# Loading K and Q in connected pairs of rows, feeding the first dummy products from a ready constant, and moving small steps in a channel-attention and two-MLP kernel

**Profiler page.** How to read it: one execution, slowest core, us unless ns; L and a number is a source line. 1 busy time by engine, 2 the same in 40 slices (tenths; PEclk the granted TensorE clock), 3 DMA queues, 4 the chain that set the end, 5 groups by cost and what they waited for, 6 DMA issues and landing times.

```text
span 1036.8 us, 13694 instructions
## 1 busy us (share of the span) xinstructions
PE 1032.3 (100%) x4590; PEld 860.9 (83%) x4590; DVE 787.2 (76%) x1241; ACT 728.5 (70%) x1278; POOL 0.9 (0%) x8
## 2 busy tenths in 40 slices
PE   9999999999999999999999999999999999999998
PEld 8878888888888888888888888888888888888887
DVE  6999877667667667668888978877877877876765
ACT  6797787677667667667877757666757657666654
POOL 0000000000000000000000000000000000000000
PEclk9999999999999999999999999999999999999999
DMA  9910020110101101102131101001011010000101
GB/s 356 328 42 0 2 82 1 41 41 1 41 1 41 39 1 41 61 0 68 46 102 43 48 1 41 21 22 41 1 42 41 1 38 28 14 1 1 41 1 39
DMA packets 21862, 46.63 MB, mean 45 GB/s; under 512 B 1824, under 2 KB 10912, under 8 KB 21792
## 3 DMA queue, kind: packets, MB, share of 16 engines
q1 hardware_dynamic: 21360, 45.10, 12.3%
q10 hardware_dynamic: 432, 0.66, 0.2%
HBM read 33.29 MB, written 12.45 MB: 44 GB/s over the span
## 4 chain that ended last, share of the span: by engine, by line
PE 99%; ACT 0%; issue 0%; POOL 0%; ACTq 0%; POOLq 0%
PE sums L948 17%; PE sums L947 17%; PE sums L949 17%; PE bank_x L922 8%; PE bank_x L923 8%; PE bank_x L924 8%; PE bank_y L923 4%; PE bank_y L924 4%; PE bank_y L922 4%; PE sums L856 4%; PE bank_z L922 2%; PE bank_z L924 2%; PE bank_z L923 2%; PE bank_x L875 0%; PE sums L870 0%; PE sums L865 0%
## 5 line engine op out<-in xcount | busy, mean ns | idle before, releaser
L707 DVE SCALAR_TENSOR_TENSOR g_lo<-work,g_hi 128x512 fp32r<-128x512 f32 (+1 forms) x384 | 261.5, 682 | 52.0 <-ACT g_hi L436 46.3
L948 PE MATMUL sums<-g_lo,wo_hi 128*128 128x512 f32 (+1 forms) x768 | 297.6, 387 | 0.0
L947 PE MATMUL sums<-g_hi,wo_hi 128*128 128x512 f32 (+1 forms) x768 | 297.5, 387 | 0.0
L949 PE MATMUL sums<-g_hi,wo_lo 128*128 128x512 f32 (+1 forms) x768 | 297.2, 387 | 0.0
L423 ACT ACTIVATE work<-work 128x512 f32<-128x512 f32 (+1 forms) x192 | 120.0, 625 | 226.4 <-DVE work L680 180.2
L436 ACT ACTIVATE g_hi<-work 128x512 fp32r<-128x512 f32 (+1 forms) x384 | 235.6, 625 | 23.8 <-DVE work L700 13.4
L949 PEld LDWEIGHTS sums<-g_hi,wo_lo 128*128 128x128 f32 x768 | 144.2, 188 | 28.5
L947 PEld LDWEIGHTS sums<-g_hi,wo_hi 128*128 128x128 f32 x768 | 144.2, 188 | 28.5 <-DVE g_lo L707 0.3
L948 PEld LDWEIGHTS sums<-g_lo,wo_hi 128*128 128x128 f32 x768 | 144.2, 188 | 28.0
L680 DVE TENSOR_TENSOR work<-bank_x,work 128x512 f32<-128x512 f32 (+1 forms) x96 | 65.1, 678 | 79.0 <-PE bank_x L924 45.1
L700 DVE SCALAR_TENSOR_TENSOR work<-work 128x512 f32<-128x512 f32 x144 | 98.2, 682 | 11.0 <-ACT work L423 2.1
(11 more groups left out here) (147 smaller groups left out, 1356.2 us busy)
## 6 DMA issues: line engine op xcount, KB each, us to landing
work<-vT SPq DMA_DIRECT2D x5, 1024.0 KB, 5.2
yT<-work SPq DMA_DIRECT2D x10, 512.0 KB, 2.9
work<-yT SPq DMA_DIRECT2D x5, 1024.0 KB, 5.2
outT<-work SPq DMA_DIRECT2D x10, 512.0 KB, 2.6
early<-k SPq DMA_DIRECT2D x8, 512.0 KB, 12.2
early<-q SPq DMA_DIRECT2D x8, 512.0 KB, 13.9
work<-w_in SPq DMA_DIRECT2D x4, 512.0 KB, 11.5
early<-w_out SPq DMA_DIRECT2D x4, 512.0 KB, 12.1
```

The costliest lines, as they stand in the source:

```text
L707: nc.vector.scalar_tensor_tensor(out=g_lo[:, kk, 0:w], in0=gate_t[:, kk, 0:w], scalar=(1.0 if n < HALF_N else 1.0 / 6.0), in1=g_hi[:, kk, ...
L947: nc.tensor.matmul(out, w_hi, a_hi, start=first, stop=False)
L948: nc.tensor.matmul(out, w_hi, a_lo, start=False, stop=False)
L949: ins = nc.tensor.matmul(out, w_lo, a_hi, start=False, stop=final)
```

**Starting point.**

- device time, median of 3: 1038.36 us (1038.21 to 1038.97)
- profiled execution: its own time: 1038.66 us
- profiled execution: span: 1036.8 us
- TensorE (PE) busy: 1032.3 us (100%)
- VectorE (DVE) busy: 787.2 us (76%)
- ScalarE (ACT) busy: 728.5 us (70%)
- chain that ended last: PE 99%
- DMA moved: 46.63 MB, mean 45 GB/s

**Task.**

```python
qn = q / (norm(q, axis=1) + 1e-06)          # q, k, v: 1 x 6080 x 256, norms over the tokens
kn = k / (norm(k, axis=1) + 1e-06)
a = softmax(kn.transpose(0, 2, 1) @ qn / tau)   # 256 x 256
x = v @ a                                    # 6080 x 256
h = x @ moe_w_in
x = maximum(h, 0) ** 2 @ moe_w_out
h = x @ moe2_w_in
out = (h * clip(h + 3, 0, 6) / 6) @ moe2_w_out
```

**Patch.** K and Q are loaded two rows at a time in all chunks but the last, and the tokens of such a pair are one connected block of memory (before, partition p held the tokens 47p to 47p+46, and only the first three chunks came in pairs). The dummies take the constant that the preamble of the program fills, and there are seven instead of eight. The sums of the norms, the broadcast and the first transpose come two rows sooner. At the layer change, w_in's part 14 is prepared at step 49 instead of 47, and w_out's parts 13 and 14 at steps 50 and 52 instead of 47 and 50, with the loads in that order.

```diff
-    NORM_AT, QINV_AT, TRANSPOSE_AT = 3, 8, 14
+    NORM_AT, QINV_AT, TRANSPOSE_AT = 1, 6, 12
-    PAIRED = 3
-    WARM = 8
+    PAIRED = LAST
+    REST_BEHIND = 3
+    WARM = 7
...
-    FORMS_AT = {**{n: 2 + n for n in range(2, 6)}, **{41 + g: STEPS + g for g in range(STEPS - 1)}, 51: 2 * STEPS - 1}
-    WO_AT = {2: (3,), 3: (4, 5), 4: (6, 7), **{42 + g: (STEPS + g,) for g in range(STEPS - 2)},
-             50: (2 * STEPS - 2,), 53: (2 * STEPS - 1,)}
+    FORMS_AT = {**{n: 2 + n for n in range(2, 6)}, **{41 + g: STEPS + g for g in range(STEPS - 2)}, 49: 2 * STEPS - 2, 51: 2 * STEPS - 1}
+    WO_AT = {2: (3,), 3: (4, 5), 4: (6, 7), **{42 + g: (STEPS + g,) for g in range(STEPS - 3)},
+             50: (2 * STEPS - 3,), 52: (2 * STEPS - 2,), 53: (2 * STEPS - 1,)}
...
+    def token_block(src, c, r, rows):
+        first = (c * GROUP + r) * P
+        return src[first:first + rows * P, :].rearrange("(p r) c -> p r c", p=P)
...
             def load_rows(c, r, rows, side, loaded):
-                src = (k_rows, q_rows)[side]
                 sp.dma_start(chunks[c][:, side, r:r + rows, :],
-                             src[:, c * GROUP + r:c * GROUP + r + rows, :]).then_inc(loaded, 16)
+                             token_block((k, q)[side], c, r, rows)).then_inc(loaded, 16)
...
-            for c in range(PAIRED, KQ_LOADS):
-                rows = GROUP if c < LAST else LAST_ROWS - 1
-                for side in range(2):
-                    load_rows(c, 0, rows, side, chunk_loaded[c])
-                if c == PAIRED:
+                if c == REST_BEHIND:
                     for side, src in ((0, k), (1, q)):
                         sp.dma_start(chunks[LAST][0:REST, side, LAST_ROWS, :], src[ROWS * P:TOKENS, :]).then_inc(rest_loaded, 16)
+            for side in range(2):
+                load_rows(LAST, 0, LAST_ROWS - 1, side, head_loaded)
...
                 if s == PAIRS:
                     load_wi2(6)
-                    load_wo2(6)
-                    load_wi2(7)
                 if s > 0:
                     store(s - 1)
                 if s == PAIRS:
+                    load_wi2(7)
+                    load_wo2(6)
                     load_wo2(7)
...
-            pe.wait_ge(consts_ready, 1)
+            one = nc.const_aps.tensor(1.0, (P, P))
             for i in range(WARM):
-                nc.tensor.matmul(bank_x[1][:, 0:P], ones[:, :], ones[:, :], start=True, stop=True)
+                nc.tensor.matmul(bank_x[1][:, 0:P], one, one, start=True, stop=True)
             for c in range(SPLIT):
                 for r in range(GROUP):
-                    if c >= PAIRED:
-                        pe.wait_ge(chunk_loaded[c], 32)
-                    elif r % 2 == 0:
+                    if r % 2 == 0:
                         pe.wait_ge(pair_loaded[c][r // 2], 32)
```

More of the change, by code:

```diff
@@ L157, in channel_attention_mlps @@
         last_loaded = sem("last_loaded")
-        chunk_loaded = [sem(f"chunk_loaded{i}") for i in range(KQ_LOADS)]
+        head_loaded = sem("head_loaded")
         wi1_loaded = [sem(f"wi1_loaded{i}") for i in range(STEPS // 2)]
@@ L225, in _ @@
         def _(sp):
-            k_rows = k[0:ROWS * P, :].rearrange("(p r) c -> p r c", p=P)
-            q_rows = q[0:ROWS * P, :].rearrange("(p r) c -> p r c", p=P)
             def load_rows(c, r, rows, side, loaded):
-                src = (k_rows, q_rows)[side]
                 sp.dma_start(chunks[c][:, side, r:r + rows, :],
-                             src[:, c * GROUP + r:c * GROUP + r + rows, :]).then_inc(loaded, 16)
+                             token_block((k, q)[side], c, r, rows)).then_inc(loaded, 16)
             def load_x(s):
@@ L445, in take_sums @@
                 nc.scalar.activation(out_t[:, m, t * W:t * W + w], sums[m][t][:, 0:w], ACT.Copy).then_inc(out_ready, 1)
-            q_rows = q[0:ROWS * P, :].rearrange("(p r) c -> p r c", p=P)
             for i in range(GROUP // 2):
-                rows = slice(2 * i, 2 * i + 2)
-                act.dma_start(chunks[0][:, 1, rows, :], q_rows[:, rows, :]).then_inc(pair_loaded[0][i], 16)
+                act.dma_start(chunks[0][:, 1, 2 * i:2 * i + 2, :], token_block(q, 0, 2 * i, 2)).then_inc(pair_loaded[0][i], 16)
             act.wait_ge(table_t_set, 1)
@@ L467, in _ @@
                     continue
-                act.wait_ge(pair_loaded[c][r // 2] if c < PAIRED else chunk_loaded[c], 32)
+                act.wait_ge(pair_loaded[c][r // 2] if c < PAIRED else head_loaded, 32)
                 to = to.rearrange("p (s r) c -> p s r c", s=2)
@@ L887, in _ @@
             for c, r in split_rows:
-                if r == 0:
-                    pe.wait_ge(chunk_loaded[c], 32)
+                if r % 2 == 0 and c < LAST:
+                    pe.wait_ge(pair_loaded[c][r // 2], 32)
+                if (c, r) == (LAST, 0):
+                    pe.wait_ge(head_loaded, 32)
                 if (c, r) == (LAST, LAST_ROWS - 1):
```

**Predicted.** The prediction took TensorE as the bound nearly everywhere, busy for 1032.3 of 1036.8 us. Its gains, 0.1 + 0.2 + 0.4 + 0.1 = 0.8 us, gave 1037.6 us, range 1036.2 to 1038.9.

**Effect.** About level: a run takes 0.23% more time than it did.

The changed kernel takes 1040.83 us (median of 10 runs, 1040.63 to 1042.31), the kernel before 1038.61 us (median of 10, 1037.99 to 1039.44): 1.0023 of the time before, 95% interval 1.0015 to 1.0031. It is slower by about 2.2 us. The profiled execution took 1040.63 us, with a span of 1038.8 us, 2.0 us more than before.

What follows compares the result with a forecast made beforehand.

Steps and rivals of the forecast that it cites:

- the strongest way to slower: Kernel start: dummies end 0.7 us before the first rows, TensorE idles, fast pace about 2 us later: about 1039.0 us.
- the move of two weight parts behind the layer change: Layer change: steps behind have idle VectorE time for 2 us of work; counted as 0.1 us won.
- The gain at the gap of the layer change: Gap before the record at 540.40 us: moving two parts behind it wins 0.16 us at most; 0.1 counted.
- The start: Kernel start: dummies some 0.4 us sooner; first score gains about 0.1 us, sooner fast pace 0.2 us more.
- the two terms: Kernel start: 0.1 us from a sooner first score and 0.2 us from a sooner fast pace.
- The norms two rows forward: Before the first step: 8 records move behind the norms, softmax chain gets about 0.9 us more; 0.4 us won with gaps.
- The gap in the first step that was to close: Before the record at 68.67 us: one of a few gaps of 0.1 to 0.2 us, within the 0.4 us counted.

**Why the prediction was wrong.**

The forecast was 1037.6 us, a gain of 0.8 us; the kernel took 1040.83 us. The direction was wrong, and the strongest way to slower that was named, a slow pace of TensorE at the start that lasts 2 us longer, is not what happened in the profiled execution.

**The main cause: VectorE's crowded steps behind the layer change.** The forecast counted the move of two weight parts behind the layer change as 0.1 us won, because "the steps behind have idle VectorE time to take 2 us of work". This is the step that failed. From one step's first product into bank_z to the next one's, TensorE's steps 49, 50 and 52 grew from 10.20, 10.20 and 10.35 us to 10.55, 11.04 and 10.92 us: 1.76 us lost, against 0.30 us won in step 47. With the layer change's part of the edit alone, the trace was 1.32 us late by step 56 and the kernel took 1040.14 us beside 1038.51; with w_in's part 14 put back at step 47 and all the rest of the change kept, steps 49 and 50 went back to 10.22 and 10.20 us and the time to 1039.46 us; with the preparation of the next 1024 tokens' x taken out of steps 49 to 52 instead, steps 50 and 52 went back to 10.20 us and the time to 1039.28 us.

The error was to take idle time as an average. VectorE was 9.2 to 9.3 us busy before in steps 50, 51 and 52, of 10.2 to 10.35, and of its 0.89 idle us in step 50, 0.65 were two waits for ScalarE. And in step 49 one thing at one place held TensorE: VectorE's sum that frees a bank of partial sums for the last of the step's seven "up" products. In steps of the second MLP where that sum began up to 7.29 us after the step's first product into bank_z, TensorE did not wait for it; where it began from 7.63 us on, it did. Before the change the sum ended 7.26 us into step 49 and 7.73 us into step 50, and that product began at 8.16 in both: there was room for 0.90 and 0.43 us at most, and w_in's part put the sum of step 49 back by 1.05 us (7.63 instead of 6.58). The room was to be read from the trace before.

**What is left over travels on.** Step 50 lost most, 0.84 us, though it had one part of w_out to prepare before the change and after it. Step 49 was left late by w_in's part, and so VectorE's sums in step 50 and ScalarE's copy out of a bank, for which TensorE waits too, all started 1.07 us later in the step than before. Moving x's pieces behind the bank's sum within steps 50 and 52, so that the sum began at 6.88 and 6.91 us, took away the wait for the sum but still left these steps at 10.68 and 10.70 us (1040.16 us in all): the wait for ScalarE's copy stayed. So the price is partly the place in the step, and partly the amount of work in two neighbouring steps. The kernel before had one such wait, 0.3 us for ScalarE's copy in step 52, behind the step with w_in's last part.

**The gain at the gap of the layer change was right, and too small.** The gap in front of step 47's product vanished; 0.30 us were won there where 0.16 us was seen as the most, because the gap read was only one part of that step's wait: the record behind the late one had started late as well, 0.34 us after it instead of 0.23.

**The start: counted as 0.3 us, worth nothing at the first step.** The forecast let the load decide, with 0.1 us won at the first score and 0.2 us from a sooner fast pace. In the profiled execution the first score started 0.55 us sooner, the fast pace came 0.08 us sooner (6.03 instead of 6.11 us), and 0.30 us were left. That this is the sum of the two terms is luck: in the traces of five trial kernels with the same dummies and the same first loads as the changed kernel, the pace doubled at 4.72, 4.96, 6.30, 6.42 and 6.70 us, so a single pair of traces does not show what sooner dummies bring. What they do show is that the gain did not reach the first step. Where the pace doubled at 4.72 and 4.96 us, TensorE came to the norms 0.66 and 0.63 us sooner than in the changed kernel, but the norms started at 40.26 and 40.44 us instead of 40.27, when VectorE had added the squares, and step 0 started at 59.71 and 59.90 us instead of 59.72.

**The norms two rows forward: 0.4 us counted as won, about 0.8 us lost on the way.** The two rows are four records of 0.22 us in the traces, 0.86 us, not the eight that the forecast names beside its 0.9 us. It said that squares paired with arriving rows end sooner, so that the earlier sums should not wait. They end 0.22 us sooner (VectorE free at 40.14 instead of 40.36 us): from 17.09 us on VectorE adds 17 pairs of squares in 21.68 us without a pause, 1.28 us each, so it and not the arrival sets the end.

```profile
17.09 21.68 DVE L724 TENSOR_TENSOR early<-early 128x1024 f32<-128x1024 f32 x17 [0.27 <-ACT early L467]
```

TensorE came to the norms 1.2 us sooner, 0.86 by the rows and 0.30 by the start, waited 0.14 us for the squares and 0.63 us in front of the broadcast. With the chunks loaded in blocks of four rows the broadcast came 0.30 us sooner: with blocks of two, x's load was issued 2.2 us later and ScalarE, which rounds x ahead of the norms' root, waited 0.77 us for it. Some 0.24 us came back between the first weight products and step 0, so that step 0 started 0.39 us late. That a load lands late for a third tensor behind it in the queue was not in the forecast at all. The gap in the first step that was to close stayed, 0.47 us from start to start instead of 0.45.

The parts add up: 0.39 us before step 0, 0.30 won in step 47, 1.76 lost in steps 49, 50 and 52, and under 0.1 us in all other steps make 1.9 of the 2.0 us of span.

**What to carry to other kernels.**

Before work is moved into a step, look in that step for the instructions that the bound engine waits for, and write down how late they start there and how late they may start; the engine's idle share does not tell it. Work that does not fit is carried into the next step, so the neighbours have to have room as well. And when a transfer is cut into smaller ones, look at what stands behind it in the same queue: here the tensor that came late was not one of those whose loading was changed.

**What was not expected of the hardware.**

ScalarE had the first pair of rows at 4.18 instead of 4.67 us, though both loads have the same size and were issued at the same time: connected blocks of 256 KB against pieces spread over the whole tensor. The size of the gain is uncertain, since one more trace with the spread pieces has 4.43 us, and five more with connected blocks have 3.99 to 4.28. Later, from 20 to 30 us, the same connected blocks moved only 386 to 388 GB/s in five traces, against 407 and 408 of the loads of 512 KB in two traces with the old loading and 407 of connected blocks of 512 KB. The Trainium skill, "DMA: Bandwidth & Descriptors", section "Measured (HBM→SBUF, 128 partitions, SWDGE, issued from GpSimd)", has larger transfers come nearer to the peak; these loads are issued from SyncE, several at a time, and the rates agree in the direction.

TensorE's pace doubled at 6.11 and 6.01 us in the two traces with the dummies from 1.17 us, and at 4.72, 4.96, 6.03, 6.30, 6.42 and 6.70 us in the six with the dummies from 0.77 us. The dummies, the first loads and the first scores are the same in these six; what makes the 2 us of difference is open. The granted clock reads 1.00 in all half-microsecond windows from 4.5 to 7.0 us, at the slow pace of 0.42 us a record as at the fast one of 0.215. The Trainium skill, "TensorE: Matmul & The Clock Gate", section "Part 1: The HAM clock gate", has two states of the array's clock, 1.2 and 2.4 GHz, of which activity releases the faster; the pace agrees with this, and the column of the granted clock does not show it here.
